# Linear attention on Trainium2: the projection of the mixed last 64 tokens, by row halves instead of over all rows

### What is the reference?

```python
def _attn_ref(q, k, v, w_phi):                      # (4, 8, 576, 64) each, w_phi (64, 128)
    def phi(x):
        proj = np.einsum('bhsd,df->bhsf', x, w_phi)
        proj = proj - np.max(np.abs(proj), axis=-1, keepdims=True)
        return np.concatenate([np.exp(proj), np.exp(-proj)], axis=-1)
    q_p, k_p = (phi(q), phi(k))
    kv = np.einsum('bhsf,bhsd->bhfd', k_p, v)
    z = np.sum(k_p, axis=2)
    num = np.einsum('bhsf,bhfd->bhsd', q_p, kv)
    den = np.einsum('bhsf,bhf->bhs', q_p, z)[..., None] + 1e-06
    return (num / den).astype(np.float32)

def reference(**kwargs):
    ...
    x = np.ascontiguousarray(attn_out.transpose(0, 2, 1, 3)).reshape(B, S, H * D)   # (4, 576, 512)
    x = _moe_ref(x=x, **moe_kwargs)      # causal 5-tap conv -> sigmoid gate, * (x @ w_val), @ w_out
    return _moe2_ref(x=x, **moe2_kwargs) # one of 8 experts a token (argmax, or held from the token before), relu MLP 512-1024-512
```

### What was edited?

The layout of the inputs changes: k's four full tiles, q's four full tiles, then k's tail beside q's tail, so that one head's two tails are one 128-column operand in that head's 64 rows. The mixed projection is now one matmul a head over a half of the rows, into the last 128 columns (384 to 511) of one of two banks; k's 64 tokens come out in rows 0 to 63 and q's in rows 64 to 127. The first of these banks is also the one in which the sum over k is accumulated, so the mixed projection waits until that was read, and the sum over k waits until the mixed shift has read. There are now two mixed slabs (one a head) for k, of which rows 64 to 127 are zeroed once; the sum over k adds each with its own 65 columns of v, in place of one slab with 130. The exponentials of k are four calls a pair instead of two. The mixed q of both heads is transposed out of rows 64 to 127, into one bank.

```diff
--- before.py
+++ after.py
@@ -56,7 +56,9 @@
     FULL = S // P
     G = 2 * FULL + 1
     MIX = G - 1
-    SLABS = G + 1
+    SLABS = MIX + 4
+    KQ = SLABS + MIX
+    TAIL = 512 - 2 * D
     KVW = D + 1
     VW = MIX * KVW + 2 * KVW
     TURNS = 2
...
@@ -102,7 +104,7 @@
     SLOT = 2 * WSZ * 4
     wts = [place(f"wts{s}", [P, 2, WSZ], F32R, base + s * SLOT) for s in range(UNITS)]
     a0 = base + SLOT
-    kq_t = place("kq_t", [P, 2, 2, S], F32, a0)
+    kq_t = place("kq_t", [P, 2, 2 * S], F32, a0)
     v_sb = place("v_sb", [P, 2, VW], F32, spot["kq_t"])
     xo = place("xo", [P, 2, (FULL + 1) * P], F32, spot["v_sb"])
     kvz = place("kvz", [P, 2, 2, KVW], F32, spot["xo"])
...
@@ -218,9 +220,9 @@
         turn2 = ctx.enter_context(nc.psum_tensor("turn2", [P, 2, 512], F32))
         turn_ps = [turn2[:, i, :] for i in range(2)]
         pair_ps = ctx.enter_context(nc.psum_tensor("pair_ps", [P, 2, 512], F32))
-        mix_ps = ctx.enter_context(nc.psum_tensor("mix_ps", [P, 512], F32))
         num_ps = ctx.enter_context(nc.psum_tensor("num_ps", [P, 2, 512], F32))
-        kv_ps = ctx.enter_context(nc.psum_tensor("kv_ps", [P, 512], F32))
+        kvm_ps = ctx.enter_context(nc.psum_tensor("kvm_ps", [P, 2, 512], F32))
+        kv_ps, mix_ps = kvm_ps[:, 0, :], kvm_ps[:, 1, :]
         proj_ps = [pair_ps[:, 0, :], pair_ps[:, 1, :]]
 
         def sem(name):
@@ -310,7 +312,7 @@
 
             return TURNS * (n + 3) if n + 2 < PAIRS else TURNS * PAIRS + n + 3 - PAIRS
 
-        CONSTS = 23
+        CONSTS = 25
         PADT = 3
         PADS = -(-(SLOTT + FEWT) // PADT)
         LATE_WVAL = 7
@@ -323,7 +325,7 @@
 
         def mixed_at(n):
 
-            return 0 if n.k % 2 == 0 else G
+            return 0 if n.k % 2 == 0 else MIX + 2
 
         def rounded_in():
@@ -413,7 +415,7 @@
             def load_kq(n, par, wait):
                 if wait:
                     sp.wait_ge(projected, n.times(PROJ, -PROJ))
-                sp.dma_start(kq_t[:, par, :, :].rearrange("p a s -> p (a s)"), at_pair(kq, n)).then_inc(kq_in[par], 16)
+                sp.dma_start(kq_t[:, par, :], at_pair(kq, n)).then_inc(kq_in[par], 16)
 
             def load_v(n, par, wait):
                 if wait:
@@ -421,8 +423,8 @@
                 sp.dma_start(v_sb[:, par, :], at_pair(v_aug, n)).then_inc(v_in[par], 16)
 
             sp.dma_start(wphi[:], w_phi).then_inc(wphi_in, 16)
-            sp.dma_start(kq_t[:, 0, 0, :], kq[0][:, 0:S]).then_inc(k0_in, 16)
-            sp.dma_start(kq_t[:, 0, 1, :], kq[0][:, S:2 * S]).then_inc(kq_in[0], 16)
+            sp.dma_start(kq_t[:, 0, 0:FULL * P], kq[0][:, 0:FULL * P]).then_inc(k0_in, 16)
+            sp.dma_start(kq_t[:, 0, FULL * P:], kq[0][:, FULL * P:]).then_inc(kq_in[0], 16)
             load_kq(Step(0, 1), 1, False)
             load_v(Step(0, 0), 0, False)
             sp.dma_start(wg[:], w_gl).then_inc(consts_in, 16)
@@ -553,6 +555,8 @@
                                               base=-b * S, pattern=[[P, TT]], channel_multiplier=1))
             for g in range(GRP):
                 chain(nc.gpsimd.memset(group[g * FEW:(g + 1) * FEW, :], float(g)))
+            for first in (0, MIX + 2):
+                chain(nc.gpsimd.memset(k_phi[HALF:P, first:first + 2, :], 0.0))
             chain(nc.gpsimd.memset(cont[:], 1.0))
             chain(nc.gpsimd.memset(cont[:, :, 0:1], 0.0))
             assert made[0] == CONSTS, made[0]
@@ -642,7 +646,7 @@
                 pe.wait_ge(shifted_ok, n.times(PROJ, 3))
                 banks_free(n, 0)
                 for s in range(MIX):
-                    ins = turn_halves(shifted[:, SLABS + 1 + s, :], s * HALF)
+                    ins = turn_halves(shifted[:, SLABS + s, :], s * HALF)
                 ins.then_inc(turned, 1)
 
             def turn_x(n):
@@ -654,7 +658,11 @@
 
             def turn_mixed(n):
 
-                return turn_halves(shifted[:, SLABS + mixed_at(n), :], QMIX)
+                rows = slice(HALF, P)
+                for h in range(2):
+                    ins = nc.tensor.transpose(turn2[:, 1, QMIX + h * HALF:QMIX + (h + 1) * HALF],
+                                              shifted[rows, mixed_at(n) + h, :], ident[rows, rows])
+                return ins
 
             def product(dst, x, w, first, last):
@@ -668,7 +676,7 @@
                     for h in range(2):
                         rows = slice(h * HALF, (h + 1) * HALF)
                         ins = nc.tensor.matmul(banks[:, h, s * FEAT:(s + 1) * FEAT],
-                                               kq_t[rows, n.k % 2, which, s * P:(s + 1) * P], wphi[rows, h, :],
+                                               kq_t[rows, n.k % 2, which * FULL * P + s * P:which * FULL * P + (s + 1) * P], wphi[rows, h, :],
                                                start=True, stop=True)
                 ins.then_inc(projected, 1)
@@ -678,10 +686,12 @@
                     pe.wait_ge(shifted_ok, place_of(Step(0, 0), 0))
                 elif not (isinstance(n.loop, int) and n.k == 0):
                     pe.wait_ge(shifted_ok, n.times(PROJ, 1 - PROJ))
-                for which in range(2):
-                    for h in range(2):
-                        ins = nc.tensor.matmul(mix_ps[h * HALF:(h + 1) * HALF, which * FEAT:(which + 1) * FEAT],
-                                               kq_t[:, n.k % 2, which, FULL * P:S], wphi[:, h, :], start=True, stop=True)
+                if n.k >= 2:
+                    pe.wait_ge(kvz_ok, n.k - 1)
+                for h in range(2):
+                    rows = slice(h * HALF, (h + 1) * HALF)
+                    ins = nc.tensor.matmul(kvm_ps[:, h, TAIL:512], kq_t[rows, n.k % 2, 2 * FULL * P:2 * S], wphi[rows, h, :],
+                                           start=True, stop=True)
                 ins.then_inc(projected, 1)
 
             def project_k(n):
@@ -700,15 +710,17 @@
                 pe.wait_ge(k_phi_ok, n.times(2, f + 1))
                 if f == 0:
                     pe.wait_ge(v_in[n.k % 2], n.half_count(16))
-                for g in [MIX, *range(MIX)]:
-                    h = g // FULL
-                    at = mixed_at(n) if g == MIX else 1 + g
-                    cols = slice(0, 2 * KVW) if g == MIX else slice(h * KVW, (h + 1) * KVW)
-                    w = cols.stop - cols.start
+                if f == 0 and n.k + 1 < PAIRS:
+                    pe.wait_ge(shifted_ok, PROJ * (n.k + 1) + 1)
+                for g in [MIX, MIX + 1, *range(MIX)]:
+                    h = g - MIX if g >= MIX else g // FULL
+                    at = mixed_at(n) + h if g >= MIX else 2 + g
+                    cols = slice(f * 2 * KVW + h * KVW, f * 2 * KVW + (h + 1) * KVW)
                     for a in range(2):
-                        ins = nc.tensor.matmul(kv_ps[a * HALF:(a + 1) * HALF, f * 2 * KVW + cols.start:f * 2 * KVW + cols.stop],
+                        ins = nc.tensor.matmul(kv_ps[a * HALF:(a + 1) * HALF, cols],
                                                k_phi[:, at, f * FEAT + a * HALF:f * FEAT + (a + 1) * HALF],
-                                               v_sb[:, n.k % 2, g * KVW:g * KVW + w], start=(g == MIX), stop=(g == MIX - 1))
+                                               v_sb[:, n.k % 2, g * KVW:(g + 1) * KVW], start=(g == MIX),
+                                               stop=(g == MIX - 1))
                 if f == 1:
                     ins.then_inc(kv_summed, 1)
@@ -1009,8 +1021,7 @@
 
             def exp_q_mixed(n):
                 for f, sign in ((0, 1.0), (1, -1.0)):
-                    ins = nc.scalar.activation(q_phi[:, f, MIX, :].rearrange("p (h x) -> p h x", h=2),
-                                               turn2[:, :, QMIX:QMIX + HALF], ACT.Exp, scale=sign)
+                    ins = nc.scalar.activation(q_phi[:, f, MIX, :], turn2[:, 1, QMIX:QMIX + P], ACT.Exp, scale=sign)
                 return ins
 
             def read_kv(n):
@@ -1035,9 +1046,11 @@
 
             def exp_k(n):
                 act.wait_ge(shifted_ok, n.times(PROJ, 2))
-                at = n.k % 2
+                m = slice(mixed_at(n), mixed_at(n) + 2)
                 for f, sign in ((0, 1.0), (1, -1.0)):
-                    nc.scalar.activation(k_phi[:, at:at + G, f * FEAT:(f + 1) * FEAT], shifted[:, at:at + G, :], ACT.Exp,
+                    feats = slice(f * FEAT, (f + 1) * FEAT)
+                    nc.scalar.activation(k_phi[:, 2:2 + MIX, feats], shifted[:, 2:2 + MIX, :], ACT.Exp, scale=sign)
+                    nc.scalar.activation(k_phi[0:HALF, m, feats], shifted[0:HALF, m, :], ACT.Exp,
                                          scale=sign).then_inc(k_phi_ok, 1)
 
             def step(n, last=False):
@@ -1202,11 +1215,10 @@
 
                 start = isinstance(n.loop, int) and n.k < 2
                 banks = num_ps if start and n.k == 0 and j == 2 else pair_ps
-                src = mix_ps[:, 0:2 * FEAT] if j == 0 else banks[:].rearrange("p a x -> p (a x)")
```

(18 more changed lines are left out.)

### What does the profiler show before the change?

The page is one execution under the profiler, slowest core; times in us unless marked ns, Lnnn a source line. Parts: engine busy times, 40 slices in busy tenths (PEclk is TensorE's granted clock), DMA queues, the critical chain, the costliest instruction groups (busy, mean ns, idle before and its releaser), DMA issues.

```text
span 516.0 us, 13567 instructions
## 1 busy us (share of the span) xinstructions
PE 495.2 (96%) x5610; PEld 423.4 (82%) x5610; DVE 313.3 (61%) x507; ACT 262.1 (51%) x450; POOL 193.6 (38%) x197
## 2 busy tenths in 40 slices
PE   6999999999988999999999999999999999999993
PEld 6899999999878897778888788888887787888872
DVE  5789888899968763485517577222565669322231
ACT  3567767777873131644526575222645668222420
POOL 3029999999999102337510011000010102100001
PEclk9999999999999999999999999999999999999997
DMA  8243543423069600009579498111462897111101
GB/s 285 80 143 108 194 114 109 140 82 102 3 215 379 246 2 0 1 0 299 181 266 358 150 352 300 57 41 41 154 255 71 320 335 221 44 51 46 41 21 45
DMA packets 31359, 75.47 MB, mean 146 GB/s; under 512 B 4159, under 2 KB 4415, under 8 KB 31296
## 3 DMA queue, kind: packets, MB, share of 16 engines
q1 hardware_dynamic: 25600, 60.37, 34.8%
q0 software_dynamic: 3104, 9.46, 4.8%
q10 hardware_dynamic: 2592, 4.74, 3.1%
HBM read 57.46 MB, written 17.55 MB: 145 GB/s over the span
## 4 chain that ended last, share of the span: by engine, by line
PE 89%; DVE 6%; ACT 2%; issue 1%; POOL 0%; POOLq 0%; DVEq 0%
PE turn L661 10%; PE turn L662 10%; PE turn L663 10%; PE num_ps L661 7%; PE num_ps L662 6%; PE num_ps L663 6%; PE kv_ps L709 6%; PE pair_ps L670 6%; PE num_ps L728 6%; PE pair_ps L882 3%; PE pair_ps L661 3%; PE pair_ps L663 2%; PE turn L637 2%; PE pair_ps L662 2%; PE turn L875 2%; PE mix_ps L683 1%
## 5 line engine op out<-in xcount | busy, mean ns | idle before, releaser
L1453 DVE TENSOR_TENSOR h_t<-pair_ps,h_t 128x512 fp32r<-128x512 f32 x36 | 24.9, 691 | 93.0 <-ACT h_t L1176 93.0
L574 POOL TENSOR_TENSOR gate<-gate,tap 128x576 f32<-128x576 f32 x52 | 76.1, 1464 | 4.3
L618 POOL DMA_INDIRECT out_rows<-o_sb,meta_cur x18 | 18.7, 1040 | 144.7 <-DVE o_sb L1468 144.7
L661 PE MATMUL turn<-wts,h_t 128*128 128x512 f32 x144 | 60.1, 417 | 0.0
L661 PE MATMUL num_ps<-wts,y_t 128*128 128x512 f32 x144 | 59.5, 413 | 0.2 <-issue 0.2
L1169 ACT ACTIVATE h_sb<-num_ps 128x512 f32<-128x512 f32 x36 | 21.6, 600 | 71.4 <-PE num_ps L663 71.4
L662 PE MATMUL turn<-wts,h_t 128*128 128x512 f32 x144 | 57.0, 396 | 0.0
L662 PE MATMUL num_ps<-wts,y_t 128*128 128x512 f32 x144 | 56.9, 395 | 0.0
L663 PE MATMUL turn<-wts,h_t 128*128 128x512 f32 x144 | 56.9, 395 | 0.0
L663 PE MATMUL num_ps<-wts,y_t 128*128 128x512 f32 x144 | 56.9, 395 | 0.0
L1212 DVE TENSOR_REDUCE absmax<-pair_ps 128x8 f32<-128x1024 f32 x31 | 37.9, 1224 | 17.1 <-PE pair_ps L670 16.7
(11 more groups left out here) (211 smaller groups left out, 1086.2 us busy)
## 6 DMA issues: line engine op xcount, KB each, us to landing
ring<-in_w SPq DMA_DIRECT2D x36, 512.0 KB, 6.8
stage<-in_w SPq DMA_DIRECT2D x28, 512.0 KB, 6.7
kq_t<-in_kq SPq DMA_DIRECT2D x15, 576.0 KB, 4.8
sorted_rows<-padrow SPq DMA_DIRECT2D x9, 771.0 KB, 13.8
v_sb<-in_v_aug SPq DMA_DIRECT2D x16, 325.0 KB, 2.8
ysl<-sorted_rows ACTq DMA_DIRECT2D x18, 257.0 KB, 2.7
wout_t<-in_w_out_t SPq DMA_DIRECT2D x1, 1024.0 KB, 8.7
wval_sb<-in_w_val SPq DMA_DIRECT2D x1, 1024.0 KB, 7.3
```

Of the source, the lines that this page charges most:

```text
L574: nc.gpsimd.tensor_tensor(g, g, tap[:, t % 2, :], ALU.add).then_inc(conv_step, 1)
L661: nc.tensor.matmul(dst, x[0], w[0], start=first, stop=False)
```

### How fast was the old version?

| what | before |
|---|---|
| median of 3 runs | 517.8 us (517.72 to 518.59) |
| the profiled execution | 517.96 us, span 516.0 us, mean granted TensorE clock 0.994 |
| TensorE busy (PE) | 495.2 us (96%) |
| VectorE busy (DVE) | 313.3 us (61%) |
| ScalarE busy (ACT) | 262.1 us (51%) |
| GpSimd busy (POOL) | 193.6 us (38%) |
| chain that ended last, by engine | PE 89%, DVE 6%, ACT 2%, issue 1% |

### What did the forecast say?

TensorE was taken to set the pace from about 20 to 109 us, then VectorE and, at the end, ScalarE. Terms: -1.8 + 0.4 = -1.4, less 0.2 for added waits, so -1.2: 516.6 us, range 515.6 to 518.1.

### What happened to the run time?

The edit cost 0.58% of the run time.

The changed kernel takes 522.29 us (median of 5 runs, 520.75 to 522.57) against 518.36 us (517.72 to 519.75) of the kernel before on the same chip: ratio 1.0058, 95% interval 1.0037 to 1.0079. It is slower by 3.0 us by the ratio and by 3.9 us by the medians.

The account below looks back on a forecast made before the run.

Parts of the forecast that it names:

- Four half-row records take 0.25 us where the full-row ones took 0.49: Mixed projection of each pair on TensorE: four half-row records replace four full-row ones, 0.24 us saved.
- 0.24 - 0.05 = 0.19 of the forecast: Mixed projection and transposes per pair: 0.24 us saved, about 0.05 us lost because the two transposes cannot overlap.
- 0.2 us a pair: Net gain on TensorE for each pair of heads, from projections, sum over k and transposes together.
- 16 records of 65 columns cost what 8 of 130 did: Mixed part of the sum over k: 0.49 us against 0.51 before, counted as nothing gained.
- Nine pairs, 1.8 us: Attention where TensorE sets the pace: 0.2 us a pair over nine or so pairs gives 1.8 us.
- The gain goes to the end: From attention to the kernel's end: the net 1.2 us was taken off the total in full.
- ScalarE's term: Last exponentials at the end of attention: four calls instead of two add about 0.4 us.
- The way to slower that I named: Last six pairs: mixed shift gating the sum over k and longer ScalarE step cost 6 x 0.5 us, 519.0 us; slower 0.12.

### Why was the prediction wrong?

The forecast was 516.6 us, 1.2 us faster than before. The kernel became 522.29 us against 518.36, 3 to 4 us slower (ratio 1.0058, medians 3.9 us apart).

**The main cause was in no term of the sum: where the expert code lies in its fetch blocks.** The change adds 64 matmuls and 64 weight loads, 128 instructions, ahead of the experts. In the profiled executions (518.7 and 516.0 us of span) attention ended together (140.30 and 140.26 us), the experts began 0.1 us apart, and two waits of TensorE for its own sequencer, 1.22 and 1.28 us, at branches of untouched expert code make up 2.5 of the 2.7 us. It is shown in both directions: with 128 idle instructions more the changed kernel took 519.06 us (ratio to before 1.0008), and the kernel before with the same 128 took 522.0 (1.0079) and had the two waits (2.8 us). With 256, a whole block, the changed kernel took 521.56 and the kernel before 518.30, as without. The Trainium skill, page "Runtime: NRT & Kernel Launch", section "Instruction fetch mechanics", says that code is fetched in 16 KiB blocks of 256 instructions, and that a taken branch to a target outside the two blocks at hand must wait for a fetch. The packets of 16,384 bytes, one for 256 recorded TensorE instructions, and the two kernels' unchanged times after a shift by 256 agree with it.

The traces show the fetch itself. In the changed kernel the two branch instructions last 2.53 and 2.56 us, and the packet of code starts 0.03 and 0.12 us behind them. In the kernel before with 128 idle instructions they last 2.61 and 2.79 us, the packets starting 0.20 and 0.29 us behind. Where the packet had started 0.5 to 0.9 us ahead of the branch, as at the second of them in the kernel before, the branch lasted 1.5 to 1.9 us, and TensorE's queued matmuls hid all but 0.5 us or less of that. The third such branch lasted 0.33 to 0.35 us in every run, with no packet started from 1.2 us ahead of it to 0.9 us behind it. Why a block had been asked for or not at a given position is not shown. Nor is the rest of the difference of the medians seen, since the profiled execution was the fastest of its kernel.

**"Four half-row records take 0.25 us where the full-row ones took 0.49" was right only in the right place.** In a run that moved them right behind the projection of q they took 0.22 us. Where the change puts them, in front of the full-row numerators, they run in among the two mixed transposes, and the six records together take 59.35 - 58.85 = 0.50 us, against 67.03 - 66.38 = 0.65 for the ten before: 0.15 saved and not the 0.24 - 0.05 = 0.19 of the forecast. The numerators then pay as well: 61.60 - 59.35 = 2.25 us against 69.23 - 67.03 = 2.20. Their weight load does not start until the half-row work is through, where before it ran 0.11 us ahead. The Trainium skill, page "TensorEngine Tiling (Array Packing)", section "Key Properties", says that changing the tiling mode drains TensorE; the trace agrees, with 0.20 us from the last half-row start to the first numerator (59.15 to 59.35) where the last full-row projection before stood 0.10 us ahead of it. The mode was changed there once before, too, ahead of the full-row projection (0.15 us from the last transpose to it), and the forecast counted neither.

**"0.2 us a pair" became 0.07.** A pair went from 8.19 to 8.12 us. The mixed records saved 0.15 us, the numerators took 0.05 more, and the sum over k went from 2.46 to 2.48. That 16 records of 65 columns cost what 8 of 130 did was nearly right, off by 0.02.

**"Nine pairs, 1.8 us" became 0.2.** From the second to the eleventh copy of the sum over k, nine pairs, 74.49 us became 74.29. Nine times 0.07 is 0.6; the pauses in straight code, where TensorE waits for nothing that the trace shows, came to 0.9 us in this execution against 0.6 before (from 16 to 111 us) and took most of the rest. The first pair lost 0.51 us (its copy starts at 15.28 instead of 14.77), which was in no term either: VectorE began at 6.08 instead of 5.82 us, the second mixed projection waited 2.4 us for a shift instead of 1.8, and the first sum over k 0.2 us instead of nothing. At the end of the attention nothing was left (140.30 us against 140.26). One execution can't show more than that: the end of an unchanged attention varied by 2.3 us over four differently padded runs of the changed kernel.

**"The gain goes to the end" was not argued at all.** Over eight executions, four of each kernel with 0 to 256 idle instructions behind the attention, the attention ended up to 2.27 us apart and the first copy of the output product 0.96 us apart. By these, an estimate: of 1.2 us off the attention about 0.5 us would have arrived. A version with the mixed projection moved and two exponential calls instead of four took 518.46 us, ratio 1.0003 to the kernel before. What takes the gain up was not isolated, and a large delay (64 idle matmuls in one pair) went mostly through: 6.2 us at the end of the attention became 5.0.

**ScalarE's term was right: 0.4 us.** ScalarE's calls overlap in the records, so their price is read from the first one's start to the start of what follows. Before, 137.31 - 135.20 = 2.11 us; after, 137.35 - 134.84 = 2.51:

```profile
135.20 2.22 ACT L1040 ACTIVATE k_phi<-shifted 128x1152 f32<-128x1152 f32 x2
137.31 1.13 ACT L1070 CAST wval_hi<-wval_sb 128x512 fp32r<-128x512 f32 x2
```

```profile
134.84 1.06 ACT L1052 ACTIVATE k_phi<-shifted 128x1024 f32<-128x1024 f32 x1
137.35 1.13 ACT L1083 CAST wval_hi<-wval_sb 128x512 fp32r<-128x512 f32 x2
```

Two calls in place of the four changed nothing in the total (519.14 against 519.06 us).

**The way to slower that I named** (VectorE's mixed shift ahead of the sum over k in the last pairs, 519.0 us) did not occur: the last five pairs took 41.22 us against 41.27. The kernel did get slower, as this rival said, but for another reason.

### What carries over to other kernels?

Where a program has branches behind the place of a change, count the instructions that the change adds to TensorE: half a block of 256 moved this kernel by 3 us (0.6%), more than anything that the change did. Before a result below 1% is believed either way, pad both kernels to the same position of the branching code and compare again; 64 idle matmuls in waits that existed anyway cost nothing that could be measured (518.30 against 518.66 us). And price a small matmul by the shape of its neighbours: four half-row records and two transposes took 0.43 us where the four stood behind other half-row work, and 0.50 us where they stood right ahead of full-row work. Last, read overlapping calls from start to start and not by the sum of their durations.

### What was not expected of the hardware?

- Adding 32 useless matmuls (128 instructions) made the changed kernel faster by 0.5% (from 1.0058 to 1.0008 of the kernel before; 522.29 and 519.06 us) and the kernel before slower by 0.8% (518.81 to 522.0 us).
- A branch instruction behind which a packet of code had to start lasted 2.5 to 2.8 us in the changed kernel and in the kernel before padded by 128, and 0.33 us where none was needed.
- Straight code pauses at block borders too. In the kernel before, two of the pauses in the attention, at 72.18 and 97.10 us, come at the recorded TensorE instructions (matmuls, weight loads and the sequencer's own) with the numbers 3265 and 4545, counted from zero; in the changed kernel those at 32.80 and 67.16 us at 1217 and 3009. All four leave the remainder 193 when divided by 256. They last 0.4 to 0.6 us, and which border is hit differs from run to run.
